# Opening of a fused convolution and gated-FFN kernel: the first group's exchanged rows moved on chip by DMA, and its up passes reordered

### What does this kernel compute?

```python
# attention-like causal convolution: x (4, 4096, 192), weight_gen (4, 4096, 8, 7)
w = softmax(weight_gen, axis=-1)          # exp(w - max) / (sum + 1e-9), 7 taps
out[b, s, h, g] = sum over k of w[b, s, h, k] * x_pad[b, s + k, h, g]   # 8 heads of 24
# gated FFN on the 16384 tokens: w_gate, w_val (192, 1536), w_out (1536, 192)
g = x @ w_gate
val = x @ w_val
return (g * sigmoid(g) * val) @ w_out     # all float32
```

### What was edited?

The first group's swapped rows are no longer copied by DVE (`swap_hi`) and ACT (`swap_lo`) but by four DMA transfers within the chip, issued by SP ahead of the load of `slab` for group 2. The first up pass takes the swapped operands later. Three of the nine weight differences on PE move from before the transposes into the first up pass. A Silu of one column is put into ACT's opening. Group 1's convolution starts one step before group 0; group 2's no longer starts in group 0 but in group 1; group 1's x^T is made one slot later (slot 9).

```diff
-CONV_OF_FIRST = [1, 2, 2, 2, 2, 2, 1, 1, 0, 0, 0, 0]
+CONV_OF_FIRST = [0, 2, 2, 1, 2, 2, 1, 1, 1, 0, 0, 0]
+CONV_OF_SECOND = [2, 2, 1, 2, 2, 2, 1, 1, 0, 0, 0, 0]
+FIRST_XT_SLOT = 9
+EARLY_PIECES = len(DIFF_BANKS)        # 6 of PE_PIECES = 9
...
+RUNS_OF_FIRST = RUNS_IN_SLOT[:5] + [
+    (((1, 1), (2, 0)),), (((2, 1), (3, 0)),), (((3, 1), (4, 0)),), (((4, 1), (5, 0)),),
+    (((5, 1), (6, 0)), ((6, 1),)), (((7, 0),),), (((7, 1), (8, 0)),),
+]
...
+        def xt_slot(n):
+            return FIRST_XT_SLOT if is_first(n) else XT_SLOT
...
 # SP, ahead of load_slab(2, 0)
+            for i, (done, src, dst) in enumerate(((xt_hi_done, xt_hi[0], swap_hi[0]), (xt_split, xt_lo[0], swap_lo[0]))):
+                sp.wait_ge(done, 1)
+                sp.dma_start(dst[UPPER, :].bitcast(F32), src[LOWER, :].bitcast(F32)).then_inc(first_swap[i], 16)
+                sp.dma_start(dst[LOWER, :].bitcast(F32), src[UPPER, :].bitcast(F32)).then_inc(first_swap[i], 16)
...
 # PE, up(): the first pass
                 both(up_hi[:, 0, :], xt_hi[par], start=True)
                 both(up_lo[:, 0, :], xt_hi[par])
-                if opening:
-                    pe.wait_ge(first_swap, 1)
-                both(up_hi[:, 1, :], swap_hi[par])
-                both(up_lo[:, 1, :], swap_hi[par])
...
                 both(up_hi[:, 0, :], xt_lo[par])
                 if opening:
-                    pe.wait_ge(x_twin, 2)
+                    for piece in range(EARLY_PIECES + 1, PE_PIECES):
+                        difference(piece)
+                    pe.wait_ge(first_swap[0], 2 * 16)
+                both(up_hi[:, 1, :], swap_hi[par])
+                both(up_lo[:, 1, :], swap_hi[par])
+                if opening:
+                    pe.wait_ge(first_swap[1], 2 * 16)
                 both(up_hi[:, 1, :], swap_lo[par])
...
 # PE, opening
-            for n in range(PE_PIECES):
...
+            for n in range(EARLY_PIECES):
+                difference(n)
             pe.wait_ge(conv_steps, NC)
             transposes(0, 0)
+            difference(EARLY_PIECES)
             group(0, 0, first=True)
...
 # ACT, opening
             early_exp(1, EARLY - 1, 8)
-            act.wait_ge(xt_split, 1)
-            twin_swap(act, xt_lo[0], swap_lo[0])
+            nc.scalar.activation(silu[0][:, 0:1], ident[:, 0:1], ACT.Silu)
             act.wait_ge(xt_split, 2)
             nc.scalar.copy(tail_lo[0][UPPER, :], tail_lo[0][LOWER, :]).then_inc(x_twin, 1)
-            up_high(1)
 # ACT, group(): three up_high and three copy_diff now in group 0's slots
-                    if j == XT_SLOT + 2 and not final:
+                    if j == xt_slot(n) + 2 and not final:
                         twin_lo(act, n + 1, 1 - par)
-                    if first and j in (1, 4):
-                        up_high(2 + j // 4)
+                    if first and j in (0, 2, 5):
+                        up_high(1 + (j + 1) // 3)
+                    if first and j < PE_PIECES - EARLY_PIECES:
+                        copy_diff(EARLY_PIECES + j)
...
 # DVE, opening
-            dve.wait_ge(xt_hi_done, 1)
-            nc.vector.tensor_copy(swap_hi[0][UPPER, :], xt_hi[0][LOWER, :])
-            nc.vector.tensor_copy(swap_hi[0][LOWER, :], xt_hi[0][UPPER, :]).then_inc(first_swap, 1)
             split_xt(0, 0)
-            normalise(1, EARLY - 1, 2)
+            normalise(1, 1, 2)
             dve.wait_ge(soft_step, steps[0])
+            conv_start(1, 1, 0)
+            conv_step(1, 1, 0)
             for n in range(PEELED):
-                group(n, n % 2, n // 2, n, 0, probs_of=0 if n == EARLY - 2 else None)
+                group(n, n % 2, n // 2, n, 0, probs_of=0 if n == EARLY - 2 else None, ahead=n > 0)
 # DVE, group(): at the end of group 0
+                    if first and j == MT - 1:
+                        normalise(2, EARLY - 2, 2)
```

More of the change, by code:

```diff
@@ L87 @@
     (((6, 1), (7, 0)), ((7, 1), (8, 0))),
+]
+RUNS_OF_FIRST = RUNS_IN_SLOT[:5] + [
+    (((1, 1), (2, 0)),),
+    (((2, 1), (3, 0)),),
+    (((3, 1), (4, 0)),),
+    (((4, 1), (5, 0)),),
+    (((5, 1), (6, 0)), ((6, 1),)),
+    (((7, 0),),),
+    (((7, 1), (8, 0)),),
 ]
@@ L118 @@
 LATE_WEIGHTS = {0: 1, 3: 2, 7: 3}
+DIFF_BANKS = (4, 5, 6, 7, 0, 1)
 PE_PIECES = UP_PIECES + DOWN_PIECES
-DIFF_BANKS = (4, 5, 6, 7, 0, 1)
+EARLY_PIECES = len(DIFF_BANKS)
 HALF = P // 2
@@ L207, in build @@
         x_twin = sem("x_twin")
-        first_swap = sem("first_swap")
+        first_swap = [sem(f"first_swap{i}") for i in range(2)]
         gate_ready = sem("gate_ready")
@@ L282, in softmax_tiles, with is_first, bank @@
             return w, st, spread
-        def bank(par, j, final=False):
-            return (par + j + (j > XT_SLOT and not final)) % 2
+        def is_first(n):
+            return isinstance(n, int) and n == 0
+        def xt_slot(n):
+            return FIRST_XT_SLOT if is_first(n) else XT_SLOT
+        def bank(n, par, j, final=False):
+            return (par + j + (j > xt_slot(n) and not final)) % 2
         def place(t):
@@ L295, in xt_bank @@
         def xt_bank(g, par):
-            return 1 if isinstance(g, int) and g == 0 else par
+            return 1 - g if isinstance(g, int) and g < 2 else par
         def xt_tiles(g, par):
@@ L428, in up @@
                 elif j == 0:
-                    pe.wait_ge(x_twin, 4 * n + 3)
+                    pe.wait_ge(x_twin, 4 * n + 2)
                 if first and j * P % WCOLS == 0:
@@ L435, in up @@
                         pe.wait_ge(weights_lo, c)
-                q, b = slot(n, j), bank(par, j, final)
-                if j == XT_SLOT + 1 and not final:
+                q, b = slot(n, j), bank(n, par, j, final)
+                if j == xt_slot(n) + 1 and not final:
                     pe.wait_ge(hid_done, q)
-                elif j == XT_SLOT + 2 and not final:
+                elif j == xt_slot(n) + 2 and not final:
                     pe.wait_ge(xt_split, 2 * n + 4)
@@ L472, in up @@
                 if opening:
-                    pe.wait_ge(x_twin, 2)
+                    for piece in range(EARLY_PIECES + 1, PE_PIECES):
[5 more added lines that the diff above has]
+                    pe.wait_ge(first_swap[1], 2 * 16)
                 both(up_hi[:, 1, :], swap_lo[par])
                 if opening:
-                    pe.wait_ge(x_twin, 3)
+                    pe.wait_ge(x_twin, 2)
                 both(up_hi[:, 2, :], tail_lo[par], stop=True)
@@ L535, in group @@
                     up(n, j, par, first, final)
-                    for at, run in enumerate(RUNS_IN_SLOT[j]):
-                        if (j, at) == (XT_SLOT, 1) and not final:
+                    for at, run in enumerate((RUNS_OF_FIRST if first else RUNS_IN_SLOT)[j]):
+                        if (j, at) == (xt_slot(n), 1) and not final:
                             pe.wait_ge(conv_steps, (n + 2) * NC)
@@ L545, in group, with difference @@
                             down([(n - 1, MT + k, half, False) for k, half in run])
-            def difference(n, raw, hi):
+            def difference(n):
+                pe.wait_ge(first_hi, n + 1)
+                raw, hi, _ = up_piece(0, n) if n < UP_PIECES else down_piece(n - UP_PIECES)
                 if n >= len(DIFF_BANKS):
@@ L555, in _ @@
             pe.wait_ge(minus_ready, 1)
-            for n in range(PE_PIECES):
-                pe.wait_ge(first_hi, n + 1)
-                raw, hi, _ = up_piece(0, n) if n < UP_PIECES else down_piece(n - UP_PIECES)
-                difference(n, raw, hi)
+            for n in range(EARLY_PIECES):
+                difference(n)
             pe.wait_ge(conv_steps, NC)
             transposes(0, 0)
+            difference(EARLY_PIECES)
             group(0, 0, first=True)
@@ L606, in _ @@
                         copy_diff(n)
-            for n in range(UP_PIECES + 1, PE_PIECES):
+            for n in range(UP_PIECES + 1, EARLY_PIECES):
                 copy_diff(n)
@@ L658, in group @@
                         act.wait_ge(hid_done, q - 1)
-                    nc.scalar.activation(silu[j % 2][:], gate_ps[bank(par, j, final)], ACT.Silu).then_inc(silu_done, 1)
+                    nc.scalar.activation(silu[j % 2][:], gate_ps[bank(n, par, j, final)], ACT.Silu).then_inc(silu_done, 1)
                     if chunk is not None and (turn, j) == EXP_AT:
@@ L667, in group @@
                         copy_half(n - 1, first=isinstance(n, int) and n == 1)
-                    if j == XT_SLOT and not final:
+                    if j == xt_slot(n) and not final:
                         split_xt_hi(act, n + 1, 1 - par)
-                    if j == XT_SLOT + 1 and not final:
+                    if j == xt_slot(n) + 1 and not final:
                         twin_hi(act, n + 1, 1 - par)
-                    if j == XT_SLOT + 2 and not final:
+                    if j == xt_slot(n) + 2 and not final:
                         twin_lo(act, n + 1, 1 - par)
-                    if first and j in (1, 4):
-                        up_high(2 + j // 4)
```

(21 more changed lines are left out.)

### What does the profiler show before the change?

How to read it: one execution, slowest core, us unless ns; L and a number is a source line. 1 busy time by engine, 2 the same in 40 slices (tenths; PEclk the granted TensorE clock), 3 DMA queues, 4 the chain that set the end, 5 groups by cost and what they waited for, 6 DMA issues and landing times.

```text
span 1276.8 us, 32601 instructions
## 1 busy us (share of the span) xinstructions
PE 1256.2 (98%) x13467; PEld 1109.4 (87%) x13467; DVE 975.2 (76%) x1404; ACT 650.6 (51%) x1134; POOL 6.6 (1%) x14
## 2 busy tenths in 40 slices
PE   5999999999999999999999999999999999999998
PEld 3898888888888888888888888888888888888887
DVE  7988778777787788777787777887778877777843
ACT  6455565445645446554464454555455454544543
POOL 0000000000000000000000000000000000100000
PEclk9999999999999999999999999999999999999999
DMA  9111001110111110011110011101111100110000
GB/s 290 61 45 35 23 33 45 44 45 17 42 32 45 45 45 14 32 45 44 45 33 26 32 45 45 45 13 45 33 44 45 45 14 33 44 45 14 14 14 14
DMA packets 13953, 53.31 MB, mean 42 GB/s; under 512 B 1392, under 2 KB 5232, under 8 KB 13680
## 3 DMA queue, kind: packets, MB, share of 16 engines
q1 hardware_dynamic: 13808, 51.25, 11.8%
HBM read 38.66 MB, written 12.58 MB: 40 GB/s over the span
## 4 chain that ended last, share of the span: by engine, by line
PE 97%; DVE 1%; ACT 1%; DMA 1%; issue 0%; SPq 0%; DVEq 0%; ACTq 0%
PE ps L449 60%; PE ps L500 34%; PE ps L450 1%; PE ps L420 1%; PE ps L552 1%; DMA up_raw<-in_moe_w_val 1%; DVE up_lo L808 0%; DVE hid L822 0%; PE ps L553 0%; DVE prod L735 0%; DVE attn L740 0%; DVE hid_lo L766 0%; ACT L659 0%; ACT up_hi L614 0%; ACT silu L659 0%
## 5 line engine op out<-in xcount | busy, mean ns | idle before, releaser
L659 ACT ACTIVATE silu<-ps 128x512 f32<-128x512 f32 x384 | 229.9, 599 | 558.0 <-PE ps L449 556.4
L500 PE MATMUL ps<-down_w,hid_hi 64*128 64x384 f32 x3072 | 463.3, 356 | 0.0
L822 DVE TENSOR_TENSOR hid<-ps,silu 128x512 f32<-128x512 f32 x384 | 264.4, 689 | 255.5 <-PE ps L450 142.6
L500 PE MATMUL ps<-down_w,hid_lo 64*128 64x192 f32 x3072 | 391.1, 250 | 0.0
L500 PEld LDWEIGHTS ps<-down_w,hid_lo 64*128 64x128 f32 x3072 | 294.2, 187 | 12.9
L500 PEld LDWEIGHTS ps<-down_w,hid_hi 64*128 64x128 f32 x3072 | 289.7, 184 | 11.0
L766 DVE TENSOR_TENSOR hid_lo<-hid,hid_hi 128x512 fp32r<-128x512 f32 x384 | 262.1, 682 | 4.6 <-ACT hid_hi L634 4.6
L634 ACT CAST hid_hi<-hid 128x512 fp32r<-128x512 f32 x384 | 235.2, 613 | 12.8 <-PE ps L500 11.1
L735 DVE TENSOR_TENSOR prod<-slab,probs 128x768 f32<-128x768 f32 x192 | 182.8, 953 | 4.5 <-DMA slab<-in_x 0.6
L449 PE MATMUL ps<-xt_hi,up_hi 64*128 64x512 f32 x384 | 150.8, 393 | 4.4 <-DVE hid L822 3.7
L740 DVE TENSOR_TENSOR attn<-attn,prod 128x768 f32<-128x768 f32 x160 | 152.3, 952 | 0.0
(11 more groups left out here) (88 smaller groups left out, 2661.3 us busy)
## 6 DMA issues: line engine op xcount, KB each, us to landing
slab<-in_x SPq DMA_DIRECT2D x29, 960.0 KB
out<-out_sb SPq DMA_DIRECT2D x31, 384.0 KB, 2.3
probs<-in_weight_gen SPq DMA_DIRECT2D x1, 2912.0 KB, 16.8
slab<-in_x SPq DMA_DIRECT2D x2, 840.0 KB
up_raw<-in_moe_w_gate SPq DMA_DIRECT2D x4, 288.0 KB, 9.0
down_raw<-in_moe_w_out SPq DMA_DIRECT2D x2, 576.0 KB, 8.3
up_raw<-in_moe_w_val SPq DMA_DIRECT2D x4, 192.0 KB, 11.2
slab<-in_x SPq DMA_DIRECT2D x2, 288.0 KB, 6.2
```

The lines of the kernel that those rows point to most:

```text
L500: last = nc.tensor.matmul(down_ps[:, place(t), 0:width], part[rows, t * P:(t + 1) * P], down_w[rows, j, 0:width], start=enters and (j, hal ...
L659: nc.scalar.activation(silu[j % 2][:], gate_ps[bank(par, j, final)], ACT.Silu).then_inc(silu_done, 1)
L822: nc.vector.tensor_tensor(hid[j % RING][:], value_ps[bank(par, j, final)], silu[j % 2][:], ALU.mult).then_inc(hid_done, 1)
```

### What were the times without the change?

| what | value |
|---|---|
| median of 3 runs | 1274.5 us (1274.34 to 1276.94) |
| profiled execution, its own time | 1278.55 us |
| its span | 1276.8 us |
| PE busy | 1256.2 us, 98% of the span |
| DVE busy | 975.2 us, 76% |
| ACT busy | 650.6 us, 51% |
| share of PE in the chain that ended last | 97% |
| mean DMA rate, and in the first fortieth of the span | 42 GB/s, 290 GB/s |

### What did the forecast say?

PE, busy 98% of the span, was taken as the bound, so only its idle time in the opening and first two groups counted. The sum 5.7 - 2.5 + 1.5 = +4.7 gave 1279 us, 8 in 10 between 1269 and 1284.

### Faster or slower?

The kernel now needs 0.94% more time.

The changed kernel takes 1287.12 us (median of 6 runs, 1285.72 to 1289.27) against 1274.68 us of the kernel before (1274.34 to 1276.94): ratio 1.0094, 95% interval 1.0084 to 1.0104, slower by 12.4 us. The forecast was 1279 us, with a range from 1269 to 1284. Of 20 executions of the kernel before with a granted clock on record eleven took 1274.1 to 1274.8 us and nine, at a slightly lower mean clock, 1276.1 to 1277.4 us, so that two medians can lie a microsecond apart where the ratio over all executions shows no difference.

A forecast was written before the change was run, and what follows sets the result against it.

The forecast's parts named there:

- The main cause: Group 0's first slice: transfers queue behind the loads, swapped rows land near 33 us, PE stands for about 8 us.
- First failing term: Group 0: after the late landing, the third slice starts near 36 us instead of 30.47, +5.7 us.
- Second failing term: Group 0, 40 to 45 us: two fewer convolution steps by slot 7 relieve full VectorE and idle PE, -2.5 us.
- Third term: Group 1: x^T is ready one slot later and its last copies hold PE, about +1.5 us.
- The strongest way to the other side: Opening: transfers land about 2 us after issue, third slice starts near 27, about 1270.5 us; chance of faster 0.27.

### Why was the prediction right in its direction and wrong in its size?

**The main cause, forecast rightly.** The on-chip transfers that bring the first group's swapped rows land far too late, since they stand behind the opening's loads on the DMA engines. The forecast had them there near 33 us; PE went on with them at 33.86, after standing 10.73 us. With the rows copied by VectorE and ScalarE again, and all else of the change kept, the kernel took 1276.18 us (1.0001 of before, 0.9992 to 1.0011), against 1287.12 us (1.0094) with the transfers: within that interval all of the loss is theirs. With the 3 MB of late taps loaded behind them instead of ahead, they landed in 5.8 us instead of 13.9, and the time was 1281.08 us: most of the landing is set by what stands ahead, not by the transfer itself.

The Trainium skill says in "DMA: Bandwidth & Descriptors", section "Issuing engines are not separate DMA queues", that starting transfers from several engines only saves the issue time. The run with the transfers on ScalarE's queue bears that out for the kernel as it is: 13.2 and 14.8 us to land, 1290.5 us in all. It goes no further than that: with the load of the taps cut into small packets as well, transfers on ScalarE's queue landed in 7.9 and 8.4 us, ahead of much of a load whose issue had begun over 5 us before theirs.

**First failing term: the third slice 5.7 us later.** Forecast were the landing near 33 us and some 3 us of passes behind it. Between the two traces it was 8.5 us (38.99 against 30.47). The landing came 0.9 us after the forecast's 33, and the sum had no price for the clock: it fell from full to half while PE stood, and PE ran at half rate for 4.1 us after it went on, about 2 us lost. Where PE was kept busy through the wait, the clock stayed full and that stretch took 1.6 us less; the total did not move (1288.28 us), and in its trace the rows landed 0.6 us later and the clock fell elsewhere.

**Second failing term: 2.5 us taken back later in group 0.** VectorE was to have two convolution steps less there, and PE to idle less. The sum took this gain off the median of the kernel before, but read it in the one execution that was profiled, and that one took 1278.55 us against a median of 1274.68 us. Between the two traces more came back than forecast: PE's wait of 1.93 us is gone, and the changed kernel, 8.4 us behind at the third slice's Silu, is 4.9 behind at the eleventh's. (At the tenth's it is 3.7, but there group 1's x^T is already made in the kernel before and not yet in the changed one.) Part of these 3.5 us is a loss that most executions of the kernel before do not have:

```profile
10.82 1.62 PE L552 MATMUL ps<-up_raw,ident 128*128 128x384 f32 x2 [10.82 <-ACT up_hi L596]
...
43.63 0.46 PE L449 MATMUL ps<-xt_hi,up_hi 64*128 64x512 f32 x1 [1.93 <-DVE hid L822]
```
```profile
45.00:46.00 1.00, 1.00 (x8) 0.88 (x7) 1.00 (x2) 0.00 (x0) 0.00 (x0) 0.50 0.00 0
46.00:47.00 1.00, 1.00 (x8) 0.92 (x6) 1.00 (x2) 0.00 (x0) 0.00 (x0) 0.50 0.04 8
```

Behind the 1.93 us the clock fell to half from 44 to beyond 47 us. Of 20 timed executions of this kernel eleven show a mean granted clock of 1.0 and took 1274.1 to 1274.8 us; the nine with 0.998 or 0.999 took 1276.1 to 1277.4 us, 2.4 us more on average, and the profiled one has 0.998. (Where the slow stretch lay in the nine was not traced.) It lies above even those. PE also began later in it, at 10.82 us, than in the six other traces (8.98 to 9.79), on work that the change does not touch; that this makes up the rest is an estimate, since no second execution of the kernel before was traced.

**Third term: 1.5 us lost at group 1.** The mechanism was as forecast (x^T one slot later, its last copies not ready in time); the wait measured 2.40 us, and 2.39 to 2.40 in every trace of a kernel with that order. How much a half clock behind it adds varies: from there to the next Silu took 2.4 us in the changed kernel's trace and 3.6 in that with the rows copied by the engines. Another 0.7 us, which the sum had at nothing, went within group 1 (7.4 us behind at its first Silu, 8.2 at group 2's): PE waits there 0.44 or 0.45 us for a `hid` in every trace with the new order and not in that of before.

**What the sum should have been.** Between the two traces it is 7.6 us (8.4 lost, 3.5 back, 2.5 and 0.7 lost again, 0.5 back later) instead of the forecast's 4.7. The other 4.8 of the measured 12.4 us are the distance of the two profiled executions from their medians, 3.9 us over before and 0.9 us under after. Against the kernel with the rows copied by the engines the sum is shorter: the wait, 10.73 - 0.28 us, and about 2 us of half clock, together some 12.5 us. Measured are 0.93% of 1274.7 us by the ratios, 11.9 us, or 10.9 us between the medians. The rest of the change, without the transfers, comes to nothing within 0.1%; that in it earlier x^T and a table loaded in time are weighed up by the wait at group 1 is read from the traces and not tried apart.

**The strongest way to the other side** was that the transfers land about 2 us after issue, as a load does on an empty queue. They took 13.9 us; even with the late taps out of the way it was 5.8.

### What carries over to other kernels?

A small transfer that an engine waits for cost here what stood ahead of it: read the DMA rate and the landing times of that stretch before moving copies of 0.4 to 0.6 us from an engine to DMA. When a long wait of PE is forecast, add the slow stretch behind it (here some 2 us behind 10.73). And before gains are read from a profiled execution, compare its own time with the median of the timed runs: one that lies 3.9 us above holds losses that the kernel does not usually have.

### What did the runs show of the hardware that was not expected?

With transfers on two queues the DMA engines alternated by packet, not by byte: from 26 to 30 us the loads got 59 packets and the swapped rows 57, but 1.37 MB against 0.11 MB. Splitting the load so that its rows came in 1792-byte pieces gave 175 packets against 172 and 0.28 MB each in 2 us; with it the landing went from 13.2 and 14.8 to 7.9 and 8.4 us, and the time from 1.0113 to 1.0064 of before. The Trainium skill states the alternation in "DMA: Bandwidth & Descriptors", section "Queues, rings and completion order": an engine "round-robins between the queue rows it has work for, at *packet* granularity". The traces agree in their counts. Part of the earlier landing can also come from the pieces being issued over 13 us instead of one, so that fewer stood ahead. Why the second queue's first packet came only after 25 us, over 5 us after the issue at 19.73, and so in both of these runs, stays open.

The same wait of 2.4 us before group 1 was followed by half clock in four traces (the rows copied by the engines, the transfers on ScalarE's queue with large and with small packets, and PE kept busy through the long wait) and by full clock in two (the changed kernel and that with the late taps loaded behind). It seems to differ between executions of one kernel too: three of the changed kernel's six have a mean granted clock of 0.996 (1285.7 to 1286.7 us, the traced one among them), three 0.993 or 0.994 (1287.5 to 1289.3 us). What decides it was not tried.
